# In the first tile's half steps with level products, the high and low parts of the gated values are moved ahead of ScalarE's coefficient copies and VectorE's scaling

**Profiler page.** One profiled execution on the slowest core, in us unless ns is written; L12 is line 12 of the kernel. 1 busy time (PEld: TensorE's weight loads), 2 busy tenths in 40 slices (PEclk: granted clock), 3 DMA queues, 4 the chain that ended last, 5 costly groups with the idle time before them and its releaser, 6 DMA issues.

```text
span 994.6 us, 25154 instructions
## 1 busy us (share of the span) xinstructions
PE 949.1 (95%) x9584; PEld 780.7 (78%) x9584; DVE 562.2 (57%) x1086; ACT 511.1 (51%) x1458; POOL 239.1 (24%) x175
## 2 busy tenths in 40 slices
PE   5668889999999999999999999999999999999998
PEld 3458888787778777778778888888888888888887
DVE  6948887877786687778634334343343433433433
ACT  4756765765766576566655455443232332322422
POOL 7972555152324414240000022420000000000000
PEclk9669999999999999999999999999999999999999
DMA  9653323443342334332103112301010010000000
GB/s 317 183 146 101 108 69 102 126 120 95 84 127 50 98 107 136 96 84 80 21 12 105 39 48 96 127 1 64 1 63 0 0 63 0 32 32 0 33 1 32
DMA packets 66239, 74.60 MB, mean 75 GB/s; under 512 B 31456, under 2 KB 46176, under 8 KB 64736
## 3 DMA queue, kind: packets, MB, share of 16 engines
q1 hardware_dynamic: 54128, 63.72, 21.2%
q10 hardware_dynamic: 12016, 9.53, 3.4%
HBM read 58.29 MB, written 14.94 MB: 74 GB/s over the span
## 4 chain that ended last, share of the span: by engine, by line
PE 85%; DVE 6%; DMA 2%; issue 2%; ACT 2%; POOL 1%; SPq 1%; ACTq 0%; POOLq 0%; DVEq 0%
PE acc_ps L1022 13%; PE h_ps L1003 13%; PE acc_ps L1024 12%; PE acc_ps L1023 12%; PE h_ps L1004 12%; PE h_ps L1005 12%; PE a_ps L922 2%; DVE rk L554 2%; PE a_ps L971 2%; PE a_ps L976 2%; PE a_ps L935 1%; PE a_ps L949 1%; PE a_ps L932 1%; DVE coef L501 1%; DMA nat<-nat_dram 1%
## 5 line engine op out<-in xcount | busy, mean ns | idle before, releaser
L1003 PE MATMUL h_ps<-x_hi,win_hi 128*128 128x512 f32 (+1 forms) x624 | 236.5, 379 | 16.9 <-DVE g_lo L618 9.8
L618 DVE TENSOR_TENSOR g_lo<-h_ps,g_hi 128x512 fp32r<-128x512 f32 (+1 forms) x208 | 134.8, 648 | 190.2 <-ACT g_hi L796 190.0
L1022 PE MATMUL acc_ps<-g_hi,wout_hi 128*128 128x512 f32 (+1 forms) x624 | 240.3, 385 | 0.0
L796 ACT CAST g_hi<-h_ps 128x512 fp32r<-128x512 f32 (+1 forms) x208 | 115.2, 554 | 232.9 <-PE acc_ps L1024 198.4
L1004 PE MATMUL h_ps<-x_lo,win_hi 128*128 128x512 f32 (+1 forms) x624 | 234.0, 375 | 0.0
L1005 PE MATMUL h_ps<-x_hi,win_lo 128*128 128x512 f32 (+1 forms) x624 | 233.8, 375 | 0.0
L1024 PE MATMUL acc_ps<-g_hi,wout_lo 128*128 128x512 f32 (+1 forms) x624 | 233.1, 374 | 0.0
L1023 PE MATMUL acc_ps<-g_lo,wout_hi 128*128 128x512 f32 (+1 forms) x624 | 233.1, 374 | 0.0
L1003 PEld LDWEIGHTS h_ps<-x_hi,win_hi 128*128 128x128 f32 x624 | 118.7, 190 | 43.4 <-issue 15.4
L1022 PEld LDWEIGHTS acc_ps<-g_hi,wout_hi 128*128 128x128 f32 x624 | 117.9, 189 | 24.3 <-issue 4.4
L1005 PEld LDWEIGHTS h_ps<-x_hi,win_lo 128*128 128x128 f32 x624 | 118.9, 191 | 20.6
(11 more groups left out here) (94 smaller groups left out, 934.8 us busy)
## 6 DMA issues: line engine op xcount, KB each, us to landing
nat<-nat_dram SPq DMA_DIRECT2D x11, 1152.0 KB, 7.4
rk<-dt_dram SPq DMA_DIRECT2D x24, 448.0 KB, 5.4
stage<-wt_dram SPq DMA_DIRECT2D x19, 384.0 KB, 3.1
wb<-dt_dram SPq DMA_DIRECT2D x24, 224.0 KB, 3.6
v_sb<-v_dram SPq DMA_DIRECT2D x24, 192.0 KB, 3.5
a_sb<-coef_dram SPq DMA_DIRECT2D x288, 2.0 KB
z_dram<-ys SPq DMA_DIRECT2D x6, 768.0 KB, 4.9
xn<-z_dram SPq DMA_DIRECT2D x6, 768.0 KB, 5.2
```

The lines of the kernel that those rows point to most:

```text
L618: nc.vector.tensor_tensor(g_lo[:, f % 2, cols], h_ps[f % 2][:, cols], g_hi[:, f % 2, cols].bitcast(F32), ALU.subtract).then_inc(S["g_lo_re ...
L796: nc.scalar.copy(g_hi[:, f % 2, cols], h_ps[f % 2][:, cols]).then_inc(S["g_hi_ready"], 1)
L1003: nc.tensor.matmul(h, win_hi[:, p, c, of], x_hi[:, c, cols], start=(c == 0), stop=False)
L1022: nc.tensor.matmul(acc, wout_hi[:, f // 2, f % 2, of], hi, start=(f == 0), stop=False)
```

**Old kernel.**

| | before |
|---|---|
| time, median of 3 (us) | 995.22 (994.4 to 995.67) |
| profiled execution (us) | 996.42 |
| its span (us) | 994.6 |
| TensorE matmul busy | 949.1 us, 95% |
| VectorE busy | 562.2 us, 57% |
| ScalarE busy | 511.1 us, 51% |
| TensorE busy in 75 to 200 us | 21.52, 22.92, 22.14, 22.79, 23.48 of each 25 us |
| VectorE busy in the same | 20.54, 22.62, 21.09, 18.82, 21.50 |
| ScalarE busy in the same | 16.53, 17.47, 16.66, 14.88, 19.12 |

**Computes.**

```python
for t in range(S):
    cur = np.einsum('bhd,bhe->bhde', u[None] * kt, vt)
    y[:, :, t] = np.einsum('bhd,bhde->bhe', rt, state + cur)
    state = wt[:, :, :, None] * state + np.einsum('bhd,bhe->bhde', kt, vt)
...
h = x @ w_in                      # layer 0
g = np.where(h > 0.0, h, alpha * (np.exp(np.minimum(h, 0.0)) - 1.0))
x = g @ w_out
h = x @ w_in                      # layer 1, other weights
g = h * (1.0 / (1.0 + np.exp(-h)))
x = g @ w_out
```

**Patch.** In a half step of the first tile (v is 0 or 1) whose slot is even (13 of the 27), the high part is made before `slot0`'s copies and the low part before the scaling. The numbering of waits is not touched. All other steps keep their order.

```diff
@@ VectorE, step
                 if not end or f < FC - 2:
                     gate(*follow)
+                if isinstance(v, int) and v < 2 and slots and slots[0][2] % 2 == 0:
+                    low_g(*follow[1:])
+                    for i, b, s in slots:
+                        double(i, b, s)
+                        sums(i, b, s)
+                    return
                 for i, b, s in slots:
                     update(i, b, s)
                     double(i, b, s)
@@ ScalarE, step
                 if not end or f < FC - 2:
                     expo(*follow)
+                if isinstance(v, int) and v < 2 and slots and slots[0][2] % 2 == 0:
+                    high_g(*follow[1:])
+                    for i, b, s in slots:
+                        slot(i, b, s)
+                    return
                 for i, b, s in slots:
                     slot(i, b, s)
                 if not end or f < FC - 2:
```

**Outcome.** The kernel now needs 1.7% more time.

| | before | after |
|---|---|---|
| time, median (us) | 995.44 (994.4 to 998.44, 4 runs) | 1013.42 (1012.67 to 1014.49, 4 runs) |
| ratio to before | 1 | 1.0174, 95% interval 1.0159 to 1.0189 |
| profiled execution, its span (us) | 996.42, 994.6 | 1012.67, 1010.9 |
| TensorE's waits from 65 to 230 us, sum (us) | 12.5 | 27.3 |
| of these in front of keys_values | 0.3 | 15.0 |

The kernel is 18 us slower. The span is 16.3 us longer, and TensorE's busy time is the same within 1 us (949.1 before, 948.2 after), so the time is in waits. The page of the kernel after: its span, the busy shares, and the granted clock in 40 equal slices of the span, in tenths of full speed.

What follows compares the result with a forecast made beforehand. TensorE was taken to set the pace from 75 us to the end. 995.2 us plus 8 to 11 net over 13 pairs plus 1 for VectorE was put at 1004.5 us, range 998 to 1012.

Steps and rivals of the forecast that it cites:

- the mechanism of the loss: First tile, ScalarE: high part waits for down, delaying copies; keys_values 1.4 us later, net loss 8 to 11 us over pairs.
- The stated sum: Whole kernel: 995.2 + 8 to 11 for the pairs + 1 for VectorE, stated as 1004.5 us.
- the credit: First tile, TensorE before an up: waits for the low part go, 9.4 us in 13 waits, about 0.7 a pair.
- A term too small: VectorE, first tile: low part waits for down, scaling and next state update move back, adding 1 to 2 us.
- The strongest way to the other side: Copies before keys_values have slack in most pairs, hiding the delay: 987 us; faster by over 0.2% had chance 0.07.

Runs made afterwards that it cites:

- VectorE's part alone: Kernel before with only the low part moved ahead of the scaling on VectorE, ScalarE keeping its old order with the copies first: 1022.44 us, ratio 1.0251.

**Why the prediction was wrong.**

Predicted were 1004.5 us (998 to 1012) and slower with a chance of 0.89; measured 1013.42 us. The direction was right, and so was the mechanism of the loss; the gain set against it was too large, and the size came out at half. The stated sum also lies near the low end of its own terms: 995.2 with 8 to 11 and 1 to 2 added is 1004.2 to 1008.2 us.

**The main cause, foreseen.** A pair here is two half steps, one with the level products and one with the `keys_values` that needs them; there are 13 in the first tile. The change puts the high part of the gated values ahead of ScalarE's copies of the attention coefficients, but its buffer is free only when the down product of two blocks before is done, so ScalarE stands, then makes the high part and only then copies, and TensorE waits for the copies in front of `keys_values`. TensorE's waits there grew from 0.3 to 15.0 us, 12 waits of 1.25 us each. With four buffers in place of two, so that the high part needn't wait for down, the loss fell from 1.74% to 0.49%, about 12 of 17 us, while the same four buffers did nothing for the kernel before (ratio 1.0000). And with ScalarE's order alone the kernel took 1009.72 us, ratio 1.0120, with 15.3 us in front of `keys_values`. The prediction had 1.4 us a pair for this, 17 us in 12 pairs: near enough, and slightly too much. ScalarE stood 1.37 us in front of the high part, with the level products, which the copies behind it need, already done. The Trainium skill, Trainium Architecture — The Big Picture, section "Inside one NeuronCore", says that every engine has an instruction stream of its own and that the engines synchronize only through semaphores. The trace agrees: the high part started 0.09 us behind the end of down, and the copies only behind the high part.

**The step that failed: the credit.** The prediction took off TensorE's waits for the low part in front of an up in full, 9.4 us. They went down only from 9.8 to 6.9 us, by 2.9. It had read one such wait, in front of the up behind `keys_values`, and took all of them to be of that kind. But only 5.3 of the 9.8 us stood behind `keys_values`, and these went in full. 4.1 us stood in front of an up behind a down, which in three of the four waits for the low part of an odd half step; there the change leaves VectorE's order as it was, with the state update and the scaling ahead of the low part, and these waits rose to 6.4 us. Half of that rise is in the longest one, 2.05 us before and 3.26 after: one copy of the scaling took 1.64 us in place of 0.43, beside work on GpSimd. Others are new: 0.82 us in the pair shown, 0.79 in another.

**What the prediction left out: the gate, and the way round.** The high part waits for two things, the down that frees its buffer and the gate that makes its values; the prediction had only down. In four pairs the gate was the later one, and the copies started 2.8 to 4.7 us behind the start of the level products' transposes, against 0.45 before and 1.86 in an ordinary pair. Most of this could be read before the change: in these four half steps the gate already ended 0.75 to 3.67 us behind the transposes, because it stands on VectorE behind the scaling of the odd half step before. The change added 0.6 to 0.7 us in three of them and 1.7 in one. That part fits a delay that goes in a circle: late copies, late `keys_values`, late update and scaling, late gate, late high part, late copies again. The prediction priced one pair from fixed start times and multiplied by 12, so it could not have it. No run separates what the circle costs.

**A term too small.** For VectorE the prediction added 1 to 2 us. In the trace, the other waits of TensorE (for the scaled keys, for the input's low part, inside a down, and one inside the level products for which the profile shows no releaser) went from 2.4 to 5.4 us, so 3.0 us. By the runs, VectorE's order on top of ScalarE's is the step from 1.0120 to 1.0174, about 5 us, with intervals that just fail to meet.

**The sum by what was measured.** 14.7 more in front of `keys_values`, 2.9 less on the low part, 3.0 more elsewhere, gives 14.8 us, of the span's 16.3. In the same way the whole change with four buffers has 19.2 - 12.5 = 6.7 us more in waits and a span 6.7 us longer. (By the medians it is 4.9 us for four buffers; the 6.7 are those of the two profiled executions.) The remaining 1.5 us of the whole change are partly in the rows themselves: between the end of the level products and `keys_values` a pair lost 1.35 us (4.93 against 3.58), while the profile shows 1.27 of it as a wait.

**The strongest way to the other side.** The prediction said that copies with slack in front of `keys_values` in most pairs would give 987 us (995.2 less 9.4, plus 1 for VectorE). In eight of the 13 pairs there was none: `keys_values` starts 0.2 us or less behind the copies, or waits for them. Four had 0.5 to 1.2 us and the one with an empty half step 3.3 us. After the change 12 of the 13 wait.

**What stays open.** With the wait for down gone the change is still 0.49% slower. The trace puts 7.4 of 8.6 us in front of `keys_values` into six pairs in which the gate came late. But with four buffers and the order changed only in the seven half steps that mostly follow a scaling on VectorE, the kernel took 998.96 us, ratio 1.0014, where 4 to 7 us more than before were expected; with the order changed only in the six others it took 997.92 us, ratio 1.0015. The location of the waits is shown, their price in time is not.

**What to carry to other kernels.**

Before an operation is moved ahead on an in-order engine, list all that it waits for itself, its buffer and its input: what comes late makes everything now behind it late too. Here down ended 0.8 us after the gate in the pair shown, and the copies that TensorE needed next were behind. Before a group of waits is credited to a change, sort them by what stands in front of each: one row of the profile held waits of two kinds here, and only one kind, 5.3 of 9.8 us, went. A wait is worth its full length only if the engine that released it isn't delayed by the same change; where two engines feed each other, follow the delay once around the loop into the next pair before multiplying. And halves that leave part of a tile unused offer further buffers at no cost in memory, though they pay only where something waits for a freed buffer: under the old order they gave nothing.

**What the runs showed of the hardware.**

TensorE's granted clock fell behind a long wait. In the kernel after, TensorE stood 3.26 us in front of an up at 173.41; stretches of 2 us from there on (stretch, length, busy time and count of PE, PEld, DVE, ACT, POOL, then the granted clock, DMA share and GB/s):

```profile
170.00:172.00 2.00, 0.15 (x2) 0.00 (x0) 2.00 (x2) 0.35 (x1) 2.00 (x2) 1.00 0.01 1
172.00:174.00 2.00, 0.59 (x2) 0.59 (x3) 1.69 (x4) 0.27 (x1) 2.00 (x2) 0.73 0.03 8
174.00:176.00 2.00, 2.00 (x28) 1.77 (x29) 0.42 (x1) 0.36 (x2) 1.92 (x3) 0.50 0.11 26
176.00:178.00 2.00, 2.00 (x97) 1.96 (x88) 0.43 (x1) 0.54 (x2) 1.86 (x3) 0.50 0.14 14
178.00:180.00 2.00, 2.00 (x12) 2.00 (x12) 0.00 (x0) 0.30 (x2) 1.92 (x3) 0.57 0.10 6
180.00:182.00 2.00, 1.86 (x16) 1.66 (x14) 1.90 (x4) 1.92 (x13) 1.37 (x2) 1.00 0.05 3
```

0.50 is the lower level, 1.2 of 2.4 GHz. It stayed for some 6 us although TensorE was busy again for all of them, so by half of those 6 us, an estimate, the wait cost up to 3 us more than its length. The waits of 1.2 to 1.4 us in front of `keys_values` had no such effect: from 75 to 150 us the granted clock is 1.00, with seven of them, and also with the 2.1 us in front of a level product for which the profile shows no releaser. The kernel before has two waits of 2.0 us, the first ending at 88.75; its granted clock is 0.50 from 89 to 91 us, 0.73 from 91 to 93 and 1.00 again from 93. In the two stretches of 25 us with these waits it is 0.93 on the mean, in the kernel after 0.96 and 0.91 in two, so the whole change paid no more for the clock than the kernel before. With VectorE's part alone, with several waits of 2.6 to 5.9 us, the clock is 0.86 to 0.93 in each 25 us from 100 to 225 us. That run has waits as large as those of the whole change, 27.5 and 27.3 us, but TensorE is busy for 11 us longer with the same 9,584 matmuls, and the run took 9 us more.

A copy on VectorE took longer beside work on GpSimd. From 75 to 230 us of the kernels before and after, the copy `e_rk` of 112x512 (L552) took 0.42 to 0.43 us in all 35 cases in which GpSimd stood still, and 0.52 to 1.64 us in all 15 in which it worked at the same time. This is how the longest wait for a low part grew from 2.05 to 3.26 us: GpSimd worked from 169.43 on, and the copy started at 169.92. In the kernel before, the same copy was over at 160.70 and GpSimd started at 161.83.
